# Two-layer feed-forward after chunked attention: token tiles of 480 for tiles of 384, and feature-major outputs in both layers

### Which function is being tuned?

```python
def _attn_ref(q, k, v):                    # q, k, v: (4, 8, 576, 64)
    B, H, S, D = q.shape
    chunk = 64
    nc = S // chunk
    scale = 1.0 / np.sqrt(D)
    q_c = q.reshape(B, H, nc, chunk, D)    # and k_c, v_c likewise
...
    scores = scale * np.matmul(q_c, k_c.transpose(0, 1, 2, 4, 3))
    scores = scores - np.max(scores, axis=-1, keepdims=True)
    attn = np.exp(scores)
    attn = attn / (np.sum(attn, axis=-1, keepdims=True) + 1e-09)
    out = np.matmul(attn, v_c)
...
def _moe_ref(x, w_in, w_out, s, b):        # x: (2304, 512), w_in: (512, 2048), w_out: (2048, 512)
    h = x @ w_in
    r = np.maximum(h, 0.0)
    g = s * (r * r) + b
    return g @ w_out

def _moe2_ref(x, w_in, w_out):
    h = x @ w_in
    sp = np.where(h > 20.0, h, np.log1p(np.exp(np.minimum(h, 20.0))))
    g = h * np.tanh(sp)
    return g @ w_out
```

### Which lines change?

The token tiles become one of 384 and four of 480, so both layers have 5 x 16 steps in place of 6 x 16. Layer 2's down-projection now puts features on partitions as layer 1's does, 12 matmuls of the tile's width, and the output is written as (512, 2304) and transposed on the host; the staging buffer and the blocks of 128 at the end are gone, and ScalarE copies four rows of features per tile in place of three blocks of tokens. Attention's score matmuls use all four quadrants of the array, in PSUM halves beside the values'; the transposed probabilities are copied over the probabilities; a unit's values and the next unit's scores follow each other in one slot, before the down-projection. The fifteen units lie at steps 3, 6, 10, 13, 17 and so on, four of them in tile 0. Loops of the engines are written out. The last three weight pieces use one of the two load buffers.

```diff
+TILES = [(0, 384)] + [(384 + 480 * i, 480) for i in range(4)]
+NT = len(TILES)
+MAXTOK = max(n for _, n in TILES)
+EARLY = 3
 W_CAP = float(np.exp(20.0) * (np.exp(20.0) + 2.0))
+VALUES_STEP = dict(zip(range(EARLY, NATT), [3, 6, 10, 13, 17, 21, 25, 29, 33, 37, 41, 45, 49, 55, 61]))
+SCORES_STEP = {k: VALUES_STEP.get(k - 1, 0) for k in VALUES_STEP}
+TRANSPOSE_STEP = {k: SCORES_STEP[k] + 2 for k in VALUES_STEP}
+SCORES_AT = {s: k for k, s in SCORES_STEP.items()}
+SOFTMAX_AT = {s + 1: k for k, s in SCORES_STEP.items()}
+TRANSPOSE_AT = {s: k for k, s in TRANSPOSE_STEP.items()}
+VALUES_AT = {s: k for k, s in VALUES_STEP.items()}
+for _k, _s in VALUES_STEP.items():
+    assert TRANSPOSE_STEP[_k] < _s
...
-        acts = sb("acts", [P, NT, KD, TOK])
+        acts = sb("acts", [P, KD, TOKENS])
...
+                v=words[:, 2 * half:3 * half].rearrange("p (i n) -> p i n", i=BLOCKS),
+                probs=words[:, 3 * half:4 * half])
...
-        staged = area[:, 2 * TOK + att_words:2 * TOK + att_words + PER * D].rearrange("p (j n) -> p j n", j=PER)
...
+        sums = ctx.enter_context(nc.psum_tensor("sums", [P, KD, 512], F32))
+        pre = ctx.enter_context(nc.psum_tensor("pre", [P, 4, 512], F32))
+        att_banks = [pre[:, 2:4, :], sums[:, 0:2, :], sums[:, 2:4, :]]
+        def values_of(which):
+            return att_banks[which][:, :, 0:256].rearrange("p h (b t) -> p b h t", b=2)
+        def scores_of(which):
+            return att_banks[which][:, :, 256:512].rearrange("p a (i n) -> p a i n", i=KD)
...
             def att_scores(k, which=0):
+                if k < EARLY:
+                    pe.wait_ge(qk_loaded[which], 16)
+                else:
+                    pe.wait_ge(qk_loaded[0], 16 * (k - EARLY + 2))
+                    pe.wait_ge(probs_t_done, k if k > EARLY else 1)
                 b = sets[which]
-                s = att_banks[which][0][:, :].rearrange("p (i n) -> p i n", i=BLOCKS)
-                for i in range(BLOCKS):
-                    for a in range(2):
+                s = scores_of(which)
+                for i in range(KD):
+                    for a, c in ((0, 0), (1, 1), (0, 1), (1, 0)):
                         rows = slice(a * CHUNK, (a + 1) * CHUNK)
-                        last = nc.tensor.matmul(s[rows, i, :], b["qk"][rows, i, :], b["qk"][rows, BLOCKS + i, :],
-                                                start=True, stop=True)
+                        cols = slice(c * CHUNK, (c + 1) * CHUNK)
+                        last = nc.tensor.matmul(s[cols, a, i, :], b["qk"][rows, 2 * i + c, :],
+                                                b["qk"][rows, BLOCKS + 2 * i + c, :], start=True, stop=True)
                 last.then_inc(scores_ready, 1)
-            def att_transpose(k, which=0, early=False):
-                if not early:
-                    pe.wait_ge(probs_t_done, k)
+            def att_transpose(k, which=0):
                 pe.wait_ge(probs_ready, k + 1)
-                for p in range(KD):
-                    last = nc.tensor.transpose(att_banks[which][1][:, p * P:(p + 1) * P],
-                                               sets[which]["probs"][:, 2 * p:2 * p + 2, :].rearrange("p c n -> p (c n)"),
-                                               ident[:, :])
+                for t in range(KD):
+                    a, b = t // 2, t % 2
+                    last = nc.tensor.transpose(att_banks[which][:, a, 256 + b * P:256 + (b + 1) * P],
+                                               sets[which]["probs"][:, t * P:(t + 1) * P], ident[:, :])
                 last.then_inc(transposed, 1)
...
+            def att_values(k, which=0):
+                pe.wait_ge(v_loaded[which], 16 if k < EARLY else 16 * (k - EARLY + 2))
                 pe.wait_ge(probs_t_done, k + 1)
-            def att_values(k, which=0):
-                b = sets[which]
-                for p in range(KD):
-                    for c, a in ((0, 0), (1, 1), (0, 1), (1, 0)):
-                        rows = slice(c * CHUNK, (c + 1) * CHUNK)
-                        cols = slice(a * CHUNK, (a + 1) * CHUNK)
-                        last = nc.tensor.matmul(att_banks[which][c][cols, p * CHUNK:(p + 1) * CHUNK],
-                                                b["v"][rows, 2 * p + a, :], b["probs_t"][rows, p, cols],
-                                                start=True, stop=True)
+                if k >= EARLY:
+                    pe.wait_ge(att_done, k if k > EARLY else 1)
+                v = sets[which]["v"]
+                probs_t = sets[which]["probs"].rearrange("p (t c n) -> p t c n", t=KD, c=2)
+                o = values_of(which)
+                for b in range(2):
+                    for c in range(2):
+                        for h, a in ((0, 0), (1, 1), (0, 1), (1, 0)):
+                            rows = slice(h * CHUNK, (h + 1) * CHUNK)
+                            cols = slice(a * CHUNK, (a + 1) * CHUNK)
+                            last = nc.tensor.matmul(o[cols, b, h, c * CHUNK:(c + 1) * CHUNK],
+                                                    v[rows, 4 * a + 2 * b + c, :], probs_t[rows, 2 * a + b, c, :],
+                                                    start=True, stop=True)
                 last.then_inc(att_ready, 1)
...
+            def down(T, f):
                 n = KF * T + f
+                layer, first = T // NT, T % NT == 0
                 pe.wait_ge(g_ready, n + 1)
                 if first:
-                    pe.wait_ge(w_split, SPLIT_INDEX[0]["out", f // 2] + 1)
+                    pe.wait_ge(w_split, SPLIT_INDEX[layer]["out", f // 2] + 1)
                 for d in range(KD):
-                    if f == 0 and not first:
-                        pe.wait_ge((y_act, y_dve)[d % 2], 2 * (T - 1) + d // 2 + 1)
+                    if f == 0 and T > 0:
+                        pe.wait_ge(*evicted(T - 1, d))
                     col = slice(d * P, (d + 1) * P)
                     w_hi, w_lo = down_hi[:, f // 2, f % 2, col], down_lo[:, f // 2, f % 2, col]
-                    y = sums[d][:, 0:TOK]
-                    nc.tensor.matmul(y, w_hi, g_hi[:, f % 2, :], start=f == 0, stop=False)
-                    nc.tensor.matmul(y, w_hi, g_lo[:, f % 2, :], start=False, stop=False)
-                    last = nc.tensor.matmul(y, w_lo, g_hi[:, f % 2, :], start=False, stop=f == KF - 1)
+                    gh, gl = g_hi[:, f % 2, 0:width(T)], g_lo[:, f % 2, 0:width(T)]
+                    y = sums[:, d, 0:width(T)]
+                    nc.tensor.matmul(y, w_hi, gh, start=f == 0, stop=False)
+                    nc.tensor.matmul(y, w_hi, gl, start=False, stop=False)
+                    last = nc.tensor.matmul(y, w_lo, gh, start=False, stop=f == KF - 1)
...
-            def down2(T, f, first=False, end=None):
-                n = KF * T + f
-                if end is None:
-                    pe.wait_ge(g_ready, n + 1)
-                if first:
-                    pe.wait_ge(w_split, SPLIT_INDEX[1]["out", f // 2] + 1)
-                    if f == 0:
-                        pe.wait_ge(y_act, 2 * NT)
-                        pe.wait_ge(y_dve, 2 * NT)
-                w_hi, w_lo = down_hi[:, f // 2, f % 2, :], down_lo[:, f // 2, f % 2, :]
-                for j in range(PER):
-                    if end is not None:
-                        pe.wait_ge(end_lo, PER * end + j + 1)
-                    if f == 0 and not first:
-                        pe.wait_ge(out_staged, PER * (T - NT - 1) + j + 1)
-                    tok = slice(j * P, (j + 1) * P)
-                    y = sums[j][:, :]
-                    nc.tensor.matmul(y, g_hi[:, f % 2, tok], w_hi, start=f == 0, stop=False)
-                    nc.tensor.matmul(y, g_hi[:, f % 2, tok], w_lo, start=False, stop=False)
-                    last = nc.tensor.matmul(y, g_lo[:, f % 2, tok], w_hi, start=False, stop=f == KF - 1)
-                    if f == KF - 1 and j < PER - 1:
-                        last.then_inc(out_ready, 1)
-                last.then_inc(down_done, 1)
...
+            for T in range(2 * NT):
+                lag = LAG1 if T < NT else LAG2
                 for f in range(KF):
-                    up(T, f, False, 1)
-                    if f < LAG2:
-                        down2(T - 1, KF + f - LAG2)
-                    else:
-                        down2(T, f - LAG2)
+                    step = KF * T + f
+                    up(T, f)
+                    if step in VALUES_AT:
+                        att_values(VALUES_AT[step])
+                    if step in SCORES_AT:
+                        att_scores(SCORES_AT[step])
+                    if T == NT and f < LAG2:
+                        if f < LAG1:
+                            down(T - 1, KF + f - LAG1)
+                    elif step >= lag:
+                        down((step - lag) // KF, (step - lag) % KF)
...
-            def end_hi_blocks(end):
-                n = KF * 2 * NT - 2 + end
-                act.wait_ge(down_done, n - 1)
```

(304 more changed lines are left out.)

372 lines of the change are left out of this document (126 added, 246 removed).

### What did one profiled run look like?

The page is one execution under the profiler, slowest core; times in us unless marked ns, Lnnn a source line. Parts: engine busy times, 40 slices in busy tenths (PEclk is TensorE's granted clock), DMA queues, the critical chain, the costliest instruction groups (busy, mean ns, idle before and its releaser), DMA issues.

```text
span 866.9 us, 14785 instructions
## 1 busy us (share of the span) xinstructions
PE 860.0 (99%) x5595; PEld 808.0 (93%) x5595; DVE 590.8 (68%) x1201; ACT 364.6 (42%) x729; POOL 0.7 (0%) x6
## 2 busy tenths in 40 slices
PE   8999999999999999999999999999999999999998
PEld 7999999999999999999999999999999999999996
DVE  6766654554554554454667988888778888788886
ACT  4543322322232232233455556446445446445444
POOL 0000000000000000000000000000000000000000
PEclk9999999999999999999999999999999999999999
DMA  6533111011101111000331000000000000000000
GB/s 217 185 140 117 61 38 37 14 37 37 38 24 36 36 36 33 15 0 25 122 128 44 25 0 38 1 1 37 1 1 36 0 0 24 12 0 0 36 0 36
DMA packets 12712, 36.21 MB, mean 42 GB/s; under 512 B 1664, under 2 KB 1664, under 8 KB 12672
## 3 DMA queue, kind: packets, MB, share of 16 engines
q1 hardware_dynamic: 12672, 35.66, 11.7%
HBM read 30.93 MB, written 4.72 MB: 41 GB/s over the span
## 4 chain that ended last, share of the span: by engine, by line
PE 96%; DVE 2%; DMA 0%; issue 0%; ACT 0%; DVEq 0%; ACTq 0%
PE bank L341 16%; PE bank L343 15%; PE bank L342 15%; PE bank L359 8%; PE bank L361 8%; PE bank L360 8%; PE bank L385 8%; PE bank L386 7%; PE bank L384 7%; PE bank L294 2%; PE bank L318 1%; PE bank L303 1%; PE bank L416 1%; DMA area<-w_in_dram 0%; DVE up_lo L657 0%
## 5 line engine op out<-in xcount | busy, mean ns | idle before, releaser
L341 PE MATMUL bank<-x_hi,up_hi 128*128 128x384 f32 x768 | 262.3, 342 | 1.0 <-DVE x_lo L672 1.0
L343 PE MATMUL bank<-x_hi,up_lo 128*128 128x384 f32 x768 | 257.9, 336 | 0.0
L342 PE MATMUL bank<-x_lo,up_hi 128*128 128x384 f32 x768 | 257.5, 335 | 0.0
L722 DVE TENSOR_TENSOR area<-area 128x384 f32<-128x384 f32 x96 | 53.5, 558 | 154.5 <-ACT area L522 154.3
L522 ACT ACTIVATE area<-bank 128x384 f32<-128x384 f32 x96 | 47.1, 491 | 253.9 <-PE bank L343 253.8
L341 PEld LDWEIGHTS bank<-x_hi,up_hi 128*128 128x128 f32 x768 | 144.2, 188 | 7.5 <-issue 1.3
L342 PEld LDWEIGHTS bank<-x_lo,up_hi 128*128 128x128 f32 x768 | 144.2, 188 | 4.0
L343 PEld LDWEIGHTS bank<-x_hi,up_lo 128*128 128x128 f32 x768 | 144.1, 188 | 0.0
L359 PE MATMUL bank<-g_hi,down_hi 128*128 128x384 f32 x384 | 128.4, 334 | 0.4 <-DVE g_lo L732 0.4
L361 PE MATMUL bank<-g_hi,down_lo 128*128 128x384 f32 x384 | 128.4, 334 | 0.0
L360 PE MATMUL bank<-g_lo,down_hi 128*128 128x384 f32 x384 | 128.3, 334 | 0.0
(11 more groups left out here) (62 smaller groups left out, 941.3 us busy)
## 6 DMA issues: line engine op xcount, KB each, us to landing
area<-qk_dram SPq DMA_DIRECT2D x16, 512.0 KB, 3.3
area<-w_in_dram SPq DMA_DIRECT2D x16, 512.0 KB, 3.3
area<-w_out_dram SPq DMA_DIRECT2D x16, 512.0 KB, 3.2
out_dram<-area SPq DMA_DIRECT2D x18, 256.0 KB, 2.1
area<-v_dram SPq DMA_DIRECT2D x16, 256.0 KB, 2.6
acts<-qk_dram SPq DMA_DIRECT2D x2, 512.0 KB, 5.1
acts<-v_dram SPq DMA_DIRECT2D x2, 256.0 KB, 6.2
s_col<-gate_scale_dram SPq DMA_DIRECT2D x1, 0.5 KB, 7.1
```

Source lines behind the costliest of these rows:

```text
L341: nc.tensor.matmul(pre, w_hi, x_hi[:, d, :], start=d == 0, stop=False)
L342: nc.tensor.matmul(pre, w_hi, x_lo[:, d, :], start=False, stop=False)
L343: last = nc.tensor.matmul(pre, w_lo, x_hi[:, d, :], start=False, stop=d == KD - 1)
L722: nc.vector.tensor_tensor(h, h, h, ALU.mult).then_inc(square_done, 1)
```

### How long did it take before?

| | |
|---|---|
| time, median of 3 runs | 869.16 us (868.71 to 869.54) |
| span of the profiled execution | 866.9 us, 14785 instructions |
| TensorE matmuls busy | 860.0 us (99%), 5595 |
| TensorE weight loads busy | 808.0 us (93%), 5595 |
| VectorE busy | 590.8 us (68%), 1201 |
| ScalarE busy | 364.6 us (42%), 729 |
| chain of waits, TensorE's share | 96% |
| granted TensorE clock | 9 in all 40 slices (9 is 90% or more) |
| DMA moved | 36.21 MB |

### What happened to the run time?

The edit saved 1.4% of the run time.

The changed kernel took 856.75 us (median, 856.42 to 857.13) against 869.35 us before, run beside it: ratio 0.9858, 95% interval 0.9844 to 0.9872. That is 12.6 us less; the profiled spans differ by 12.3 us (866.9 to 854.6).

The account below looks back on a forecast made before the run. TensorE was taken to bound nearly the whole run. 869.2 - 9.9 (attention) - 0.9 (start) - 1.5 (layer 2's steps) + 2.0 (end) = 858.9; plus 0.6 for stalls: 859.5 us, range 855.5 to 863.5.

Parts of the forecast that it names:

- attention's slots: Layer 1's fifteen attention units on TensorE's path: 0.66 us less each, 9.9 us off.
- the start: Starting chain before the layers: two of the early score groups lie on it, 0.9 us off.
- layer 2's steps: Uneven stretch costs about 0.02 us a step; 160 steps for 192, both layers in the same form: 1.5 us off.
- the end: After the last up-projection, without blocks of 128: TensorE idle about 2 us for 0.4; 2 us more with later last copy.
- stalls: Tile 0, where four units share VectorE with fourteen weight pieces: 0.6 us added.
- The four quadrants: Layer 1's attention scores on four quadrants should cost what values do: 0.46 us less a unit.
- the shared slot: Values and next scores in one slot of layer 1 save one switch of a unit: 0.2 us.
- the width gives nothing: Matmuls in the layers: time goes by columns, 0.45 ns each at either width; widening the tile saves little by itself.
- the starting chain: Chain at the kernel's start, said to hold two of the early score groups: 0.9 us off.

### Why was the prediction right: attention carried the gain, and three smaller terms missed?

The forecast was 859.5 us with a range of 855.5 to 863.5, made of 9.9 us off for attention's slots, 0.9 for the start, 1.5 for layer 2's steps, and 2.0 and 0.6 added for the end and for stalls. The kernel took 856.75 us, 12.6 less than before, inside the range.

- **The main cause is that TensorE spends less time on each of the fifteen attention units beside layer 1**: 2.59 us before, 1.86 after, 11.0 us in all. The forecast said 0.66 us a unit and it was 0.73. With the score products issued one diagonal of the array after the other, the changed kernel lost 4.6 us; with the scores in a slot of their own, 3.9; with both, 8.4. These two parts alone are two thirds of the gain.
- **The four quadrants were worth what was forecast; the shared slot was undersized.** The forecast gave 0.46 us a unit to scores on all four quadrants and 0.2 to one switch fewer. Alone in a slot, a group of scores took 0.63 us to the next matmul on four quadrants and 1.08 on two: 0.45 us. Sharing the slot with the values was worth 0.28, and 0.45 + 0.28 = 0.73. In the traces the records of 64x64 products start in rounds 58 ns apart, one record to each quadrant in use: 16 rounds on two quadrants, 8 on four. Issuing one diagonal after the other puts back only 0.28, because the diagonals overlap where they meet, which leaves 13 rounds. That a record belongs to one quadrant is inferred from these counts; the trace does not name the quadrant. Writing to two PSUM banks is not the reason: the kernel before with that alone still took 1.15 us a group. The slot's term took the way in and the way out as 0.12 us each from record lengths; by the starts they are 0.10 each, and the first round of a group behind a wide matmul is 0.05 us longer, which a group directly behind another does not pay.
- **That the width gives nothing was right, and more so than forecast.** Time went by columns, 0.45 ns each at 384, 480 and 512. With six tiles of 384 in the changed kernel it took 855.30 us against 857.19 on the same chip, 1.9 us less. In the profiles about half of the difference is in front of the first up-projection (20.77 us for 21.82), and that half may not be the width's, as the item on the start tells. A unit also costs 1.77 us at 384 and 1.86 at 480, and the first tile of layer 2, where widths meet, takes 0.7 us more than its columns.
- **The step for layer 2 was mis-sized.** The forecast took 1.5 us off for even steps, from 0.02 us a step, where 96 steps at its own 0.02 are 1.9 and the measured unevenness is 0.026. A tile of layer 2 before took 66.97 us; with both projections as twelve matmuls of 384 it takes 66.56, as in layer 1, so the form alone gives 0.41 us a tile, 2.5 us over six, and the width 0.1 us for each of its four wide tiles on top: 2.9.
- **The start gave nothing where 0.9 us was forecast.** Of the two early score groups that the forecast put on the starting chain, the second was hardly on it. After the change the chain leaves TensorE behind the first group, and VectorE, which had that group's row maxima to do, came to the second at 9.23 us, where it had been at 9.29. The first group's 0.45 us were lost ahead of it: the eighteen warm-up matmuls took 5.59 us in the profile where they had taken 5.20, and started 0.09 us later behind a wider fill of their operand, so the first scores ended at 7.6 us in both. These matmuls of 384 columns start 0.320 us apart at first and 0.173 after a point; that point lay 5.0 us into the span before and 6.1 after. Over eight profiles it lay between 4.4 and 6.7 us, and the eighteen took 4.79 to 5.80 us; the earliest was that of the six-tile kernel, and 6.1 and 6.4 are two profiles of the same changed kernel. The granted clock reads 1.00 all through; what moves the point was not tried.
- **The end cost 0.6 us, not 2.0.** TensorE waited 1.3 us for the last two gates where it had waited 0.4; the forecast said 2. VectorE's operations took 0.65 us each, as estimated, but thirteen followed the last up-projection and not ten; TensorE had three down-projections of 2.6 us to run meanwhile. The last copy and store were 0.3 us shorter. The width is not the reason: with six tiles of 384 and no blocks of 128 at the end, the end beyond its columns was as long, 5.0 us for 4.4 before.
- **The 0.6 us for stalls in the first tile did not come; 0.9 us was lost elsewhere.** TensorE waited 0.4 us once inside the first tile, before and after: with four units beside fourteen weight pieces VectorE did not fall behind. But the first two tiles of layer 2 took 0.9 us more than their columns, mostly where tiles of 384 and 480 follow each other; with six tiles of 384 that was nothing.

In the profiles: 11.0 (attention) + 2.9 (layer 2's form and the width there) + 0.05 (start), less 0.6 (end), 0.9 (first tiles of layer 2) and 0.1 (the rest of layer 1): 12.3 us, the difference of the spans. The forecast of 859.5 was 2.7 us too high: attention, layer 2 and the end came out 1.1, 1.4 and 1.4 us better than their terms, the start and the stalls 0.9 and 0.4 worse. The range held by its main term; the smaller ones were all off, and partly made up for each other.

Two statements of the Trainium skill bear on this. Its page "TensorEngine Tiling (Array Packing)", section Tiling Modes, Key Properties, says that a change of tiling mode drains the engine; this trace agrees: the last matmul ahead of a group of 64x64 products took 0.268 us to the group's start where 0.173 is usual at 384 columns, ahead of the four 128x128 transposes it took 0.173 too, and two groups that share one way in and out took 0.28 us less. The page "TensorE: Matmul & The Clock Gate", section Part 3: Packing small matmuls, The mechanism, says that a weight load overlaps running matmuls only when the group of rows differs. Both orders of the score products here change the group of rows at each product and differ only in the columns. By that rule alone they would cost the same; they took 0.93 and 0.65 us. So here it matters too which columns of the array are in use, and the measurement decides.

### What carries over to other kernels?

When the matmuls follow each other without a gap, compare the distance of their starts per column at two widths before making tiles wider: if it is the same, width buys nothing and may cost where widths meet. Look instead at what is small and of another shape in the same stream, since its entry and exit add to its work (0.2 us to 0.63 here): put such groups side by side, and feed them to all four quadrants. And take a profile's stretch of one tile with them and one without: that difference priced a unit here, at 2.59 and 1.86 us. Where an experiment is to put an order of instructions back, look in its trace whether it did: here the records showed that one diagonal after the other still ran on four quadrants where they met.

### What did the runs show of the hardware that was not expected?

- Sixteen 64x64 float32 products took 0.65 to 0.69 us in an order over four quadrants, 0.93 to 0.97 on each diagonal in turn, and 1.15 when all were on one diagonal, the last with one PSUM bank or two. In all of them the records start in rounds 58 ns apart, 8, 13 and 16 of them, so a quadrant left out of a round is time lost. Where one diagonal follows the other in the program, three rounds used all four quadrants.
- A step of twelve matmuls of 384 columns and nine of 512 took 4.186 us, one of 24 matmuls of 384, with exactly as many columns, 4.160. In the mixed form, matmuls three to six of each up-projection started about 0.18 us apart (0.176 to 0.185) and the others 0.17 to 0.175; why was not tried.
- With weight loads busy 98% of the span at 384 columns and 87% at 480, the time per column was the same to 0.2%.
